# Loads of 102 and 72 rows padded on the host to 112 and 80 rows, in a kernel of attention and two feed-forward layers on one core

## The chip, the core and the metric

One core of a Trainium2 chip. Time is device time in microseconds of one launch; smaller is better. Layout work on the host (the function `laid_out`) is outside of the time. Engines: TensorE (PE), VectorE (DVE), ScalarE (ACT), GpSimd (POOL) and SyncE (SP), which issues the DMAs.

## What is computed

```python
q, k, v: (4, 8, 576, 64)          # batch, heads, positions, head size
q_d, k_d, v_d = means of q, k, v over groups of 4 positions     # 144 groups
out_up  = repeat(softmax(q_d @ k_d.T / 8) @ v_d, 4)             # "pair" attention
out_loc = softmax(q @ k.T / 8, where |i - j| < 4) @ v           # local attention
x = (out_up + out_loc) as (2304, 512)
x = relu(x @ w_in) ** 2 @ w_out                                 # 512 -> 2048 -> 512
x = softplus(x @ w_in2) @ w_out2                                # 512 -> 2048 -> 512
```

All in float32. The matrix products of the two layers are done as three products each, with every operand split into a rounded high part and the rest.

## The kernel before

The first layer runs over 8 tiles of 288 tokens (half a batch item each), the second over 6 tiles of 384 tokens. Each tile goes through 16 chunks of 128 hidden units. Attention for tile T + 1 is done beside the matrix products of tile T. Two kinds: the pair attention, in 16 steps of two heads each (`pool_q`, `pool_k`, `pool_v`, `pair_scores` and so on), and the local attention as products on GpSimd (`score_mult` line 373, `value_mult` line 419) summed on VectorE (`score_sum` line 380, `value_sum` line 430).

Tile 0 has no tile before it to hide behind. Its local attention is done with matmuls in the functions named `first_`, over blocks of `BQ` = 96 queries against `BK` = 102 keys and values, for four head pairs j = 0 to 3, together with the first four steps of the pair attention. For a head pair j TensorE does `first_sums` (line 251, sums over groups of 4 positions of q and k), `first_scores` (lines 266 and 271), `first_turn` (line 314), `pair_turn` (line 562), `first_x` (lines 339, 344 and 348) and `pair_scores` (line 515); it does the sums and scores of j before the turns and values of j - 1. VectorE's order is written out by hand (from line 960): `first_max`, `pair_max`, `pool_v(0)`, `first_norm`, `pair_norm`, and then for each j the maximum of j, the copy of the turned block j - 1, `first_norm` of j, the split of x, `pair_up`, `pool_v(j)`, `pair_max(j)`, some `score_sum`, `pair_norm(j)`. So VectorE comes to `first_norm(0)` only behind `pool_v(0)`, which waits for a load. ScalarE does the exponentials (lines 294 and 538) and the copy of the turned pair block (line 571).

The two loads that the change touches:

- `v_first` (line 720) brings the values for the blocks of tile 0 into `v0[0:BK]`: 102 rows of 6144 bytes, 612 KB, issued once. `first_x` reads it at line 339.
- `v_grp` (lines 687 and 711) brings the values of one step of the pair attention: `GH` = 72 rows of 4096 bytes, 288 KB, 16 times. The first four go to `vg0` (line 78), the others one after the other to `vg` (line 115). `pool_v` (line 488) sums groups of 4 positions, and waits for the load (`first_vg[n]` or `v_grp_loaded`).

Every other load has 128 rows. All loads are issued by SyncE on one queue, in a fixed order from line 718. At the start none of them waits until `weight_load` of chunk 10 (line 740), which stands behind `x0_ready` and `up_ready`, the end of tile 0's attention:

```python
            first_load(0)
            first_load(1)
            sp.dma_start(v0[0:BK], v_first).then_inc(v0_loaded, 16)
            first_load_v(0)
            first_load_v(1)
            first_load(2)
            local_load_qk(1)
            weight_load(sp, 0, w1)
```

`first_load(j)` is two loads of 288 KB (`kg0` and `qg0`, j), `local_load_qk` is `kt` with 960 KB and `qt` with 576 KB, a `weight_load` (line 664) is 512 KB.

In memory `vg0` lies in the place of later chunks of `w_hi`, which are written only when the attention of tile 0 is done; `v0` has room for 128 rows, and `vg` and the three buffers behind it have places of their own in each partition.

Of the kernel before, what the change touches and what calls it, by code (L numbers as in the profile page):

```python
# [15 lines left out]
B, H, S, D = 4, 8, 576, 64  # L16
DM, FF = 512, 2048
FACTOR = 4
# [12 lines left out]
KC = DM // P  # L31
FC = FF // P
G = S // FACTOR
GH = G // 2
# [4 lines left out]
BQ = 96  # L39
NB = NT // BQ  # L40
BK = BQ + 2 * HALO
BK_AT = tuple(max(0, BQ * i - HALO) for i in range(NB))


def build(nc, q_loc, k_loc, v_loc, v_first, q_grp, k_grp, v_grp, w1, w2, out):
    with ExitStack() as ctx:
        def sem(name):
            return ctx.enter_context(nc.semaphore(name))
# [5 lines left out]
        def at(name, offset, shape, dt=F32):  # L54
            size = 1
            for n in shape[1:]:
                size *= n
            assert offset + size <= total, (name, offset, size, total)
            return nc.alloc_sbuf_tensor_at(name, shape, dt, offset=base + 4 * offset)
# [3 lines left out]
        def sb(name, shape, dt=F32):  # L63
            size = 1
            for n in shape[1:]:
                size *= n
            here = used[0]
            used[0] += (size + 7) // 8 * 8
            return at(name, here, shape, dt)
# [5 lines left out]
        FIRST_HELD = 7  # L75
        qg0 = at("qg0", FIRST_HELD * 2 * DM, [P, KC, S])
        kg0 = at("kg0", FIRST_HELD * 2 * DM + KC * S, [P, KC, S])
        vg0 = at("vg0", FIRST_HELD * 2 * DM + 2 * KC * S, [GH, KC, 2 * 2 * D, FACTOR])
        assert FIRST_HELD * 2 * DM + 2 * KC * S + KC * 2 * 2 * D * FACTOR <= FC * 2 * DM

        LATE = 10
        used[0] = (FC + LATE) * 2 * DM
        p0 = sb("p0", [P, 2, 2, NB, BK])
        pT0 = sb("pT0", [P, 2, 2, NT])
        v0 = sb("v0", [P, NB, H * D])
        mask0 = sb("mask0", [P, NB, BK])
        qk0 = sb("qk0", [P, KC, 2, G])
# [24 lines left out]
        up = sb("up", [P, KC, G])  # L112
        qg = sb("qg", [P, S])
        kg = sb("kg", [P, S])
        vg = sb("vg", [GH, 2 * 2 * D, FACTOR])
        qp = sb("qp", [P, G])
        kp = sb("kp", [P, G])
        vd = sb("vd", [GH, 2, 2, D])
# [37 lines left out]
        v0_loaded = sem("v0_loaded")  # L156
# [82 lines left out]
        def first_banks(j):  # L239
            return psum[2 * (j % 2)], psum[2 * (j % 2) + 1]  # L240
# [19 lines left out]
        def first_scores(pe, j):  # L260
            if j >= 2:
                pe.wait_ge(pT0_copied, 2 * (j - 1))
            for i in range(NB):
                for e in range(2):
                    r = slice(D * e, D * e + D)
                    nc.tensor.matmul(first_banks(j)[e][0:BQ, BK * i:BK * i + BK], qg0[r, j, BQ * i:BQ * i + BQ],
                                     kg0[r, j, BK_AT[i]:BK_AT[i] + BK], start=(i == 0), stop=False)
            if j == 0:
                pe.wait_ge(mask0_done, 2)
            for e in range(2):  # L270
                last = nc.tensor.matmul(first_banks(j)[e][0:BQ, 0:NB * BK], ident[0:BQ, 0:BQ],
                                        mask0[0:BQ].rearrange("p i k -> p (i k)"), start=False, stop=True)
            last.then_inc(s0_ready, 1)

        def first_view(j, e):
            return first_banks(j)[e][0:BQ, 0:NB * BK].rearrange("p (i k) -> p i k", i=NB)

# [210 lines left out]
        def pool_v(dve, n):  # L488
            if n < KC:
                dve.wait_ge(first_vg[n], 16)  # L490
                vs = vg0[:, n]
            else:
                dve.wait_ge(v_grp_loaded, 16 * (n - KC + 1))
                vs = vg[:]
            if n:
                dve.wait_ge(up_ps, n)
            nc.vector.tensor_reduce(vd[:].rearrange("g m h d -> g (m h d)"), vs, AX_X, ALU.add).then_inc(v_pooled, 1)
# [183 lines left out]
        def _(sp):  # L681
            def first_load(j):
                sp.dma_start(kg0[:, j], k_grp[0, j]).then_inc(first_qk[j], 16)
                sp.dma_start(qg0[:, j], q_grp[0, j]).then_inc(first_qk[j], 16)

            def first_load_v(j):
                sp.dma_start(vg0[:, j], v_grp[0, j]).then_inc(first_vg[j], 16)
# [29 lines left out]

            first_load(0)
            first_load(1)
            sp.dma_start(v0[0:BK], v_first).then_inc(v0_loaded, 16)  # L720
            first_load_v(0)
            first_load_v(1)
            first_load(2)
# [73 lines left out]
        def _(pool):  # L797
# [8 lines left out]
            for i in range(NB):  # L806
                near = BK_AT[i] - BQ * i
                last = nc.gpsimd.affine_select(out=mask0[0:BQ, i], in_=mask0[0:BQ, i], compare_op=ALU.is_ge,
# [5 lines left out]
            for i in range(NB):  # L814
                near = BK_AT[i] - BQ * i
                last = nc.gpsimd.affine_select(out=mask0[0:BQ, i], in_=mask0[0:BQ, i], compare_op=ALU.is_ge,
# [143 lines left out]
        def _(dve):  # L960

            first_max(dve, 0)
            pair_max(dve, 0)
            pool_v(dve, 0)
            first_norm(dve, 0)
            pair_norm(dve, 0)
            for j in range(1, KC):
                first_max(dve, j)
                first_turn_copy(dve, j - 1)
                first_norm(dve, j)  # L970
                first_split_lo(dve, j - 1)
                pair_up(dve, j - 1)
                pool_v(dve, j)
                pair_max(dve, j)
                for i in ((), (0,), (1, 2))[j - 1]:
                    score_sum(dve, 1, i)
                pair_norm(dve, j)
# [8 lines left out]
            def slot(T):  # L986
                A, C, A_next = (4, 5, 6) if T == 0 else (2 * T + 4, 2 * T + 5, 2 * T + 6)
                local = T < TILES - 1
                for s in range(FC):
# [38 lines left out]
                    if T == 0:  # L1028
                        if s == 0:
                            pool_v(dve, A)  # L1030
# [181 lines left out]
def laid_out(q, k, v, w_in1, w_out1, w_in2, w_out2):  # L1212
    import numpy as np


    at = np.arange(2)[:, None, None] * NT + np.arange(NC)[None, :, None] * CT + np.arange(CW)
    wide = ((0, 0), (0, 0), (HALO, HALO), (0, 0))

    def chunks(a):
        return a.reshape(B, KC, 2, 2, NC, -1, D).transpose(0, 3, 1, 4, 2, 5, 6)  # L1220

    q_loc = chunks(q).reshape(TILES, P, 2, CT, D)
    k_loc = chunks(np.pad(k, wide)[:, :, at]).reshape(TILES, P, 2, CW, D)
    v_loc = chunks(np.pad(v, wide)[:, :, at]).swapaxes(5, 6).reshape(TILES, P, 2, D, CW)
    first = np.asarray(BK_AT)[:, None] + np.arange(BK)
    v_first = v[0][:, first].transpose(2, 1, 0, 3).reshape(BK, NB, H * D)
    q_grp = q.swapaxes(2, 3).reshape(B, KC, P, S)
    k_grp = k.swapaxes(2, 3).reshape(B, KC, P, S)
    v_grp = v.reshape(B, KC, 2, 2, GH, FACTOR, D).transpose(0, 1, 4, 3, 2, 6, 5).reshape(B, KC, GH, 4 * D, FACTOR)

    def chunked(w_in, w_out):
        a = w_in.reshape(KC, P, FC, P).transpose(2, 1, 0, 3).reshape(FC, P, DM)
        return np.concatenate([a, w_out.reshape(FC, P, DM)], axis=2)

    out = {"q_loc": q_loc, "k_loc": k_loc, "v_loc": v_loc, "v_first": v_first, "q_grp": q_grp, "k_grp": k_grp, "v_grp": v_grp,
           "w1": chunked(w_in1, w_out1), "w2": chunked(w_in2, w_out2)}
    return {name: np.ascontiguousarray(a) for name, a in out.items()}
# [17 lines left out]
```

## Time and profile before

| | us |
|---|---|
| three runs | 942.06, 946.60, 947.65 |
| median | 946.6 |
| the profiled execution, whole | 948.02 |
| its span in the trace | 946.1 |
| TensorE busy in it | 902.5 (95%) |
| VectorE, ScalarE, GpSimd busy | 606.3, 441.7, 321.4 |
| mean granted clock of TensorE | 0.978 of 2.4 GHz |

The profile is of one execution. Busy times are shares of the span; the engines overlap. The trace counts an engine as idle until an instruction starts, and names what released it. DMA share is the mean busy share of the core's 16 DMA engines, and can come out a little over 1. The page gives most kinds of load a median time from issue to landing; for `vg` and `v` it gives none.

### The profile page before, as it was taken

The numbers are of one execution on the slowest core, as the hardware profiler recorded it, in microseconds if no ns is written. First come the engines' busy times: TensorE is split into PE (matmuls) and PEld (weight loads), VectorE is DVE, ScalarE is ACT, GpSimd is POOL, SyncE is SP. The second block draws the span as 40 slices with busy tenths as digits, with TensorE's granted clock in tenths as the row PEclk, the third lists the DMA queues.
The fourth block names the chain that finished last, engine by engine and source line by source line (L and its number), as shares of the span: only waits on it lengthen the run. The fifth ranks groups of instructions, "written<-read, shape, count | busy, mean of one in ns | idle before, by whom it ended". The sixth has DMA issues, their size and how long they took to land.

```text
span 946.1 us, 14913 instructions
## 1 busy us (share of the span) xinstructions
PE 902.5 (95%) x5767; PEld 841.2 (89%) x5767; DVE 606.3 (64%) x1069; ACT 441.7 (47%) x1077; POOL 321.4 (34%) x147
## 2 busy tenths in 40 slices
PE   7968779999999999999999799999999999999998
PEld 5768779999999999999989689899899998999997
DVE  2576756767667665655234477777776777777765
ACT  3557445463545545554456633533533534434433
POOL 2578967858596685857100000000000000000000
PEclk9979989999999999999999899999999999999999
DMA  9833204142312223100055310100200200100000
GB/s 246 294 139 130 80 1 143 68 130 80 131 59 89 76 68 105 43 26 1 2 170 155 112 37 1 43 26 1 67 1 1 68 1 1 67 1 1 34 1 34
DMA packets 24130, 64.56 MB, mean 68 GB/s; under 512 B 2454, under 2 KB 9622, under 8 KB 24060
## 3 DMA queue, kind: packets, MB, share of 16 engines
q1 hardware_dynamic: 24060, 63.62, 20.8%
q8 instruction: 45, 0.74, 0.3%
q14 instruction: 25, 0.20, 0.1%
HBM read 54.17 MB, written 9.44 MB: 67 GB/s over the span
## 4 chain that ended last, share of the span: by engine, by line
PE 83%; POOL 7%; DMA 3%; DVE 3%; issue 2%; ACT 1%; SPq 0%; POOLq 0%; ACTq 0%; DVEq 0%
PE bank L1172 21%; PE bank L1186 21%; PE bank L614 18%; PE bank L645 18%; POOL prod L373 3%; POOL w_lo L674 2%; POOL prod L419 2%; DMA vg<-in_v_grp 1%; DMA w_raw<-in_w 1%; PE bank L251 1%; PE bank L515 1%; PE bank L580 1%; PE bank L440 1%; PE bank L562 1%; DVE w_lo L674 1%
## 5 line engine op out<-in xcount | busy, mean ns | idle before, releaser
L614 PE MATMUL bank<-x_hi,w_hi 128*128 128x288 f32 x512 | 159.0, 311 | 14.0 <-DVE g_lo L634 6.5
L419 POOL TENSOR_TENSOR prod<-sc,vt 128x1344 f32<-128x1344 f32 x42 | 134.0, 3206 | 75.8 <-DVE sc L407 68.0
L614 PE MATMUL bank<-x_lo,w_hi 128*128 128x288 f32 x512 | 153.2, 299 | 0.0
L614 PE MATMUL bank<-x_hi,w_lo 128*128 128x288 f32 x512 | 153.1, 299 | 0.0
L645 PE MATMUL bank<-g_hi,w_hi 128*128 128x288 f32 x512 | 151.6, 296 | 0.0
L645 PE MATMUL bank<-g_hi,w_lo 128*128 128x288 f32 x512 | 151.5, 296 | 0.0
L645 PE MATMUL bank<-g_lo,w_hi 128*128 128x288 f32 x512 | 151.3, 296 | 0.0
L634 DVE TENSOR_TENSOR g_lo<-bank,g_hi 128x288 fp32r<-128x288 f32 x128 | 58.4, 456 | 142.2 <-ACT g_hi L629 142.1
L373 POOL TENSOR_TENSOR prod<-qt,kt 128x1344 f32<-128x1344 f32 x42 | 130.5, 3112 | 48.4 <-DVE sc L380 25.8
L926 ACT ACTIVATE sp_abs<-bank 128x384 f32<-128x384 f32 x96 | 47.1, 490 | 200.7 <-PE bank L1172 200.6
L1172 PE MATMUL bank<-x_hi,w_hi 128*128 128x384 f32 x384 | 130.6, 340 | 8.5 <-DVE x_lo L1081 6.4
L1172 PE MATMUL bank<-x_lo,w_hi 128*128 128x384 f32 x384 | 130.7, 340 | 0.0
L1172 PE MATMUL bank<-x_hi,w_lo 128*128 128x384 f32 x384 | 130.7, 340 | 0.0
L614 PEld LDWEIGHTS bank<-x_hi,w_hi 128*128 128x128 f32 x512 | 98.1, 192 | 20.3 <-issue 10.8
L1186 PE MATMUL bank<-w_hi,g_hi 128*128 128x512 f32 x288 | 114.6, 398 | 0.1
L1186 PE MATMUL bank<-w_hi,g_lo 128*128 128x512 f32 x288 | 114.1, 396 | 0.0
L1186 PE MATMUL bank<-w_lo,g_hi 128*128 128x512 f32 x288 | 113.7, 395 | 0.0
L624 ACT ACTIVATE relu<-bank 128x288 f32<-128x288 f32 x128 | 52.0, 406 | 114.6 <-PE bank L614 113.6
L614 PEld LDWEIGHTS bank<-x_lo,w_hi 128*128 128x128 f32 x512 | 98.5, 192 | 0.0
L614 PEld LDWEIGHTS bank<-x_hi,w_lo 128*128 128x128 f32 x512 | 98.4, 192 | 0.0
L645 PEld LDWEIGHTS bank<-g_hi,w_hi 128*128 128x128 f32 x512 | 96.9, 189 | 0.0
L645 PEld LDWEIGHTS bank<-g_lo,w_hi 128*128 128x128 f32 x512 | 96.9, 189 | 0.0
(101 smaller groups left out, 1617.8 us busy)
## 6 DMA issues: line engine op xcount, KB each, us to landing
w_raw<-in_w SPq DMA_DIRECT2D x32, 512.0 KB, 5.0
kt<-in_k_loc SPq DMA_DIRECT2D x7, 960.0 KB, 4.9
vt<-in_v_loc SPq DMA_DIRECT2D x7, 960.0 KB, 4.7
kg<-in_k_grp SPq DMA_DIRECT2D x16, 288.0 KB, 3.8
qg<-in_q_grp SPq DMA_DIRECT2D x16, 288.0 KB, 3.1
vg<-in_v_grp SPq DMA_DIRECT2D x16, 288.0 KB
x_scratch<-ys SPq DMA_DIRECT2D x32, 144.0 KB, 3.4
x_raw<-x_scratch SPq DMA_DIRECT2D x6, 768.0 KB, 4.9
```

The source lines that it names most:

```text
L251: last = nc.tensor.matmul(QK0[:, s * G:s * G + G], ident[:], g4[:, :, i], start=(i == 0), stop=(i == FACTOR - 1))
L373: nc.gpsimd.tensor_tensor(dst, qb, win, ALU.mult).then_inc(prod_ready[m % 2], 1)
L419: nc.gpsimd.tensor_tensor(dst, pb, win, ALU.mult).then_inc(prod_ready[m % 2], 1)
L440: last = nc.tensor.transpose(t_ps[:, P * t:P * t + P], o[:, TC * c + t].rearrange("p h d -> p (h d)"), ident[:])
L614: last = nc.tensor.matmul(h_ps[f % 2][:, 0:NT], w[:, f, wc], x[:, T % 2, kc], start=(kc == 0 and i == 0), stop=(kc == KC - 1 and i == 2))
L624: nc.scalar.activation(relu[:], h, ACT.Relu).then_inc(relu_done, 1)
L634: nc.vector.tensor_tensor(g_lo[:, f % 2], h_ps[f % 2][:, 0:NT], g_hi[:, f % 2].bitcast(F32), ALU.subtract).then_inc(g_ready, 1)
L645: last = nc.tensor.matmul(y_ps[d][:, 0:NT], w[:, f, wc], g[:, f % 2], start=(f == 0 and i == 0), stop=(f == FC - 1 and i == 2))
L674: e.tensor_tensor(w_lo[:, f], w_raw[:, f], w_hi[:, f].bitcast(F32), ALU.subtract).then_inc(ready, 1)
L926: nc.scalar.activation(sp_abs[:, f % 2], h_ps[f % 2][:, 0:NT2], ACT.Abs).then_inc(abs_ready, 1)
L1172: last = nc.tensor.matmul(h_ps[f % 2][:, 0:NT2], w[:, f, wc], x[:, kc], start=(kc == 0 and j == 0), stop=(kc == KC - 1 and j == 2))
L1186: last = nc.tensor.matmul(y_ps[m][:], g[:, f % 2, gc], w[:, f, DM:2 * DM], start=(f == 0 and j == 0), stop=(f == FC - 1 and j == 2))
```

## The change

The host writes `v_first` with `BKR` = 112 rows and `v_grp` with `GHR` = 80 rows, the added rows zero. The buffers `vg0` and `vg` get 80 partitions, the loads copy all 112 or 80 rows, and `pool_v` reads the first 72 as before. `first_x` still reads rows 0 to 101 of `v0`. Nothing is added to or taken from any engine, and the order of the issues is the same.

```diff
--- before.py
+++ after.py
@@ -39,6 +39,9 @@
 BQ = 96
 NB = NT // BQ
 BK = BQ + 2 * HALO
+
+BKR = (BK + 15) // 16 * 16
+GHR = (GH + 15) // 16 * 16
 BK_AT = tuple(max(0, BQ * i - HALO) for i in range(NB))
 
 
@@ -75,7 +78,7 @@
         FIRST_HELD = 7
         qg0 = at("qg0", FIRST_HELD * 2 * DM, [P, KC, S])
         kg0 = at("kg0", FIRST_HELD * 2 * DM + KC * S, [P, KC, S])
-        vg0 = at("vg0", FIRST_HELD * 2 * DM + 2 * KC * S, [GH, KC, 2 * 2 * D, FACTOR])
+        vg0 = at("vg0", FIRST_HELD * 2 * DM + 2 * KC * S, [GHR, KC, 2 * 2 * D, FACTOR])
         assert FIRST_HELD * 2 * DM + 2 * KC * S + KC * 2 * 2 * D * FACTOR <= FC * 2 * DM
 
         LATE = 10
@@ -112,7 +115,7 @@
         up = sb("up", [P, KC, G])
         qg = sb("qg", [P, S])
         kg = sb("kg", [P, S])
-        vg = sb("vg", [GH, 2 * 2 * D, FACTOR])
+        vg = sb("vg", [GHR, 2 * 2 * D, FACTOR])
         qp = sb("qp", [P, G])
         kp = sb("kp", [P, G])
         vd = sb("vd", [GH, 2, 2, D])
@@ -488,10 +491,10 @@
         def pool_v(dve, n):
             if n < KC:
                 dve.wait_ge(first_vg[n], 16)
-                vs = vg0[:, n]
+                vs = vg0[0:GH, n]
             else:
                 dve.wait_ge(v_grp_loaded, 16 * (n - KC + 1))
-                vs = vg[:]
+                vs = vg[0:GH]
             if n:
                 dve.wait_ge(up_ps, n)
             nc.vector.tensor_reduce(vd[:].rearrange("g m h d -> g (m h d)"), vs, AX_X, ALU.add).then_inc(v_pooled, 1)
@@ -717,7 +720,7 @@
 
             first_load(0)
             first_load(1)
-            sp.dma_start(v0[0:BK], v_first).then_inc(v0_loaded, 16)
+            sp.dma_start(v0[0:BKR], v_first).then_inc(v0_loaded, 16)
             first_load_v(0)
             first_load_v(1)
             first_load(2)
@@ -1223,10 +1226,13 @@
     k_loc = chunks(np.pad(k, wide)[:, :, at]).reshape(TILES, P, 2, CW, D)
     v_loc = chunks(np.pad(v, wide)[:, :, at]).swapaxes(5, 6).reshape(TILES, P, 2, D, CW)
     first = np.asarray(BK_AT)[:, None] + np.arange(BK)
-    v_first = v[0][:, first].transpose(2, 1, 0, 3).reshape(BK, NB, H * D)
+    v_first = np.zeros((BKR, NB, H * D), v.dtype)
+    v_first[:BK] = v[0][:, first].transpose(2, 1, 0, 3).reshape(BK, NB, H * D)
     q_grp = q.swapaxes(2, 3).reshape(B, KC, P, S)
     k_grp = k.swapaxes(2, 3).reshape(B, KC, P, S)
-    v_grp = v.reshape(B, KC, 2, 2, GH, FACTOR, D).transpose(0, 1, 4, 3, 2, 6, 5).reshape(B, KC, GH, 4 * D, FACTOR)
+    v_grp = np.zeros((B, KC, GHR, 4 * D, FACTOR), v.dtype)
+    halves = v.reshape(B, KC, 2, 2, GH, FACTOR, D).transpose(0, 1, 4, 3, 2, 6, 5)
+    v_grp[:, :, :GH] = halves.reshape(B, KC, GH, 4 * D, FACTOR)
 
     def chunked(w_in, w_out):
         a = w_in.reshape(KC, P, FC, P).transpose(2, 1, 0, 3).reshape(FC, P, DM)
```

## Rows read from the trace of the kernel before

**Rows 1.** The page, part 4, share of the chain that ended last by engine

```profile
PE 83%; POOL 7%; DMA 3%; DVE 3%; issue 2%; ACT 1%; SPq 0%; POOLq 0%; ACTq 0%; DVEq 0%
```

**Rows 2.** The chain of waits, 0 to 140 us: start us, us, what

```profile
3.02 13.79 DMA vg<-in_v_grp
...
21.56 1.23 PE bank L339 x12
...
30.73 0.70 PE bank L266 x12
...
32.67 0.86 DVE mx L283 x2
...
34.47 0.72 PE bank L339 x12
...
41.32 0.70 PE bank L266 x12
...
52.45 1.46 POOL prod L373
...
131.09 3.27 PE bank L614 x12
```

**Rows 3.** Timeline, 4 to 31 us: start us, us, engine, line, operation; in brackets idle before it

```profile
4.44 2.37 PE L251 MATMUL bank<-qg,ident 128*128 128x144 f32 x8 [4.44 <-DMA qg<-in_q_grp]
...
14.01 0.21 ACT L298 ACTIVATE sm<-sm 96x6 f32<-96x6 f32 x1
...
16.30 1.27 PE L271 MATMUL bank<-mask,ident 96*96 96x306 f32 x4
16.83 1.22 DVE L497 TENSOR_REDUCE vd<-vg 72x256 f32<-72x1024 f32 x1 [4.45 <-DMA vg<-in_v_grp]
...
19.09 0.70 PE L314 MATMUL bank<-ident,p 96*102 96x96 f32 x6 [1.52 <-DVE p L308]
...
19.89 0.84 DVE L283 TENSOR_REDUCE mx<-bank 96x3 f32<-96x306 f32 x2
...
20.03 0.69 PE L562 MATMUL bank<-ident,pd 72*72 72x72 f32 x8 [0.24 <-DVE pd L553]
...
20.66 0.81 DVE L323 COPY pT<-bank 102x288 f32<-102x288 f32 x2
20.76 0.70 ACT L571 ACTIVATE pdT<-bank 72x288 f32<-72x288 f32 x2 [4.33 <-PE bank L562]
...
21.36 0.20 ACT L289 ACTIVATE nb<-mx 96x6 f32<-96x6 f32 x1
...
21.56 1.23 PE L339 MATMUL bank<-pT,v 102*64 102x96 f32 x12 [0.84 <-DVE pT L323]
...
25.23 0.41 ACT L354 ACTIVATE x_hi<-bank 128x288 fp32r<-128x288 f32 x1 [1.34 <-PE bank L348]
...
30.42 0.82 DVE L553 SCALAR_TENSOR_TENSOR pd<-bank,dsm 72x288 f32<-72x288 f32 x2
```

**Rows 4.** Stretches: length, busy PE, PEld, DVE, ACT, POOL; PEclk, DMA share, GB/s

```profile
0.00:10.00 10.00, 5.56 (x30) 4.88 (x31) 0.00 (x0) 1.69 (x2) 5.33 (x22) 1.00 0.80 208
10.00:17.00 7.00, 7.00 (x42) 4.94 (x41) 1.75 (x5) 4.61 (x25) 0.00 (x0) 1.00 1.01 223
17.00:21.00 4.00, 1.97 (x17) 1.09 (x15) 3.93 (x10) 0.24 (x1) 0.00 (x0) 1.00 1.02 379
21.00:28.00 7.00, 6.44 (x43) 5.09 (x44) 3.84 (x10) 3.24 (x17) 3.00 (x1) 0.52 1.03 291
28.00:52.00 24.00, 18.66 (x165) 14.16 (x164) 14.60 (x33) 14.20 (x64) 10.78 (x5) 1.00 0.71 238
...
130.00:137.00 7.00, 5.91 (x24) 5.92 (x25) 0.00 (x0) 0.83 (x2) 3.22 (x5) 0.54 0.00 0
```

**Rows 5.** The first load of w_raw: its issue and its time to landing

```profile
L664 SPq DMA_DIRECT2D w_raw<-in_w x1: 667/667/667, 6.3 to 6.3; - x1
...
DMA to landing us min/median/max: 20.1/20.1/20.1
```

## The prediction

> **What bounds the kernel now.** I read the page first, then the chain of waits from the start to 140 us, then the timeline of the first 22 us, the time to landing of single transfers, and the bytes moved per stretch. The chain that ended last is 83% TensorE [rows 1]. The change touches loads alone, so what counts is where that chain runs through a load. It does so heavily in one place: at 3.02 us it stands 13.79 us on a `vg` load (first group of `v_grp`, 72 rows), and the pooling that reads it starts at 16.83 [rows 2]. From there it goes over VectorE, TensorE and ScalarE to the GpSimd products at 52.45, stays on GpSimd until 131.09, where TensorE takes up the second tile, and further on it is TensorE for the most part (its 83%). So a gain in the first 50 us has a path to the end: GpSimd's products from 52.45 are released by a VectorE sum that stands behind the last of the opening attention, and the late weight loads wait for that attention too.
>
> In the timeline the pooling at 16.83 had been waited for 4.45 us by VectorE, which had had nothing to do since 12.4 [rows 3]. The softmax sums that VectorE wants next were there at about 14.2 (ScalarE's 14.01 plus 0.21 [rows 3]).
>
> **Why that load is late.** SyncE issues everything on one queue. Up to and with the first `vg` stand four `kg`/`qg` loads, `v_first` and `vg`: 4 x 288 + 612 + 288 = 2052 KB, 2.10 MB (the sizes are in the description of the kernel). The core moved 10 us x 208 GB/s = 2.08 MB by 10.0 us and 7 x 223 = 1.56 MB more by 17.0 [rows 4], yet `vg` landed at 3.02 + 13.79 = 16.81 [rows 2], by when some 3.6 MB had moved. Bytes issued behind it had overtaken it: some of the DMA engines were behind the others. The backlog stays: the first weight load, issued at 6.3, has 4964 KB = 5.08 MB up to and with itself; this much had moved by 21 us (2.08 + 1.56 + 4 x 0.379 = 5.16 MB [rows 4]), but it landed 20.1 us after its issue, at 26.4 [rows 5].
>
> The Trainium skill (DMA: Bandwidth & Descriptors, section "Why a DMA increments its semaphore by 16 and not by 1") says how many engines a copy uses: the largest number up to 16 that divides the outermost size. By that rule 102 rows go over 6 engines, 72 over 12, and 112 and 80 over all 16; the busiest engine's share of `v_first` falls from 17 rows to 7 and that of a `vg` from 6 to 5. By that rule the trace agrees, in so far as bytes overtake; no row shows the engines one by one. With the rule the sum below stands; without it (a copy spread evenly whatever its rows) the change would be worth what the rival of the full DMA engines gives.
>
> **The change, part by part.** It adds and removes no instruction; the same DMAs are issued in the same order behind the same waits, and the readers take the same 102 or 72 rows.
>
> 1. *More bytes.* `v_first` 60 KB more, each of the 16 `vg` 32 KB: 572 KB over the program. Up to the first `vg` 92 KB = 0.094 MB, at 223 GB/s 0.4 us. In the first 52 us 60 + 5 x 32 = 220 KB = 0.225 MB, 1.0 us of DMA time at that pace, while DMA is busy 0.71 of 28 to 52 us [rows 4], so it ends earlier or later without a reader. Later loads have no wait on the chain. I take 0; bounds 0 and +1.0.
>
> 2. *When `vg` lands.* Below: in order of bytes, 2.20 MB moved, at 10.5 us. Above: as now, 16.8. The value I take is 10.5 to 13, because the bytes of all the others moved at that pace.
>
> 3. *What it is worth in the first head pair.* It isn't 4.45 us, since TensorE is late next. It computes without a gap from 4.44 to 17.57 (16.30 + 1.27, the mask of the second score block), and only then the turn of the first block may start. From there: the turn 0.70 and the pair turn 0.69 make 18.96 to 19.0, ScalarE copies `pdT` in 0.70, so `first_x` (line 339) starts near 19.8; VectorE's maximum and copy (0.84 + 0.81 after 17.6) end by 19.3 beside it [rows 3]. It starts at 21.56 now: -1.75 us. VectorE must have `vg` pooled in time for this only: 17.57 less 0.85 for the `p` product, less the reciprocal and 1.22 of pooling leaves until some 15.3 for the landing. So anything from 10.5 to 15 gives the same.
>
> 4. *TensorE's clock.* The granted clock was 1.00 in 10 to 17 us and 0.52 in 21 to 28 (2.4 GHz, then almost wholly 1.2) [rows 4]. Before the fall TensorE had waited 1.52 and 0.24 us for `p` and `pd` and 0.84 for `pT` [rows 3], with one more wait before the pair turn. With step 3 only the last remains. In the next head pair, which does the same work with shorter waits, the clock stood at 1.00 (28 to 52 us [rows 4]). I take it that the fall goes: from the start of line 339 to that of line 266 it took 30.73 - 21.56 = 9.17 us at the low clock, and 41.32 - 34.47 = 6.85 one head pair later at the high one [rows 2]: -2.3. Bounds 0 and -2.3.
>
> 5. *What is late next.* With both, TensorE ends the third block's scores 4.1 us earlier. VectorE and ScalarE gain less: their softmax of the second block starts at 19.8 in place of 21.36 (-1.56) and runs at its own pace, but for ScalarE's 1.34 us of waiting for `first_x`, of which some 0.8 go (TensorE's share of step 4 that lies ahead of it is a little over half). So the pair normalisation ends about 2.4 us earlier, at 28.9 in place of 30.42 + 0.82 = 31.24 [rows 3]. The next maximum started at 32.67 [rows 2] for TensorE's sake; now it starts behind the normalisation, at 28.9: -3.8. The loads of the third and fourth head pair are in by then with their own margin.
>
> 6. *From there to the end.* Everything up to the product at 52.45 follows VectorE, TensorE and ScalarE, so it shifts by 3.8. So do the weight loads that wait for it, GpSimd's chain and TensorE's start at 131.09. GpSimd could begin its first two products before 25 us, as `qt` lands earlier, but it then waits for VectorE's sums in any case: 0.
>
> Sum: -1.75 - 2.3 + 0.25 for the side that gains less = -3.8. The profiled execution took 948.02 (span 946.1 and 1.9 around it), 1.4 over the median of 946.6. It would become 944.2, and the median 942.8.
>
> **The rivals.**
>
> *The clock falls all the same*, as it goes by more than those waits. Then steps 1 to 3 only, -1.75: 944.9. For it: TensorE still waits nearly 0.8 us before line 339, right where it fell. Against: the same wait a head pair later was no harm.
>
> *One fall more goes or shortens.* The stretch 130 to 137 us stands at 0.54 with 5.91 us of TensorE work [rows 4]; at the full clock that work would take half, so up to 2.9 us. With the shift the phase of these falls moves: 942.8 - 2.9 = 939.9. Against: the wait for GpSimd before 131.09 stays.
>
> *The DMA engines are full anyway.* Their mean busy share is 1.01 to 1.03 from 10 to 28 us [rows 4]; if this is real, there is no idle engine for the rows to move to, and the change only adds its bytes: `vg` lands where it did, plus 0.4 us: 947.0. Against: the overtaking, and 379 GB/s in 17 to 21 against 223 before, at the same share.
>
> *The first scores start later.* This is the one that ends slower. The first matmul waits at 4.44 us for a `qg` load [rows 3], with `v_first` and two `vg` issued right behind the first head pairs' loads. Spread over all engines, they compete on every engine with what is still landing. Behind this wait TensorE is dense up to 17.57, so each microsecond is one for all. The price is at most the time of these 1188 KB (1.22 MB) at 223 GB/s, 5.5 us; against it stand the 1.75 of step 3, so it decides from 1.75 on. With 2.5 to 5.5 it ends 0.7 to 3.7 over; the middle is 948.8. Against: they are issued behind, and so far the first loads landed in the order of their bytes.
>
> **How the numbers follow.** Chances: forecast 0.50, clock falls all the same 0.19, one fall more goes 0.13, DMA full anyway 0.12, first scores later 0.06. Predicted is the forecast's 942.8. The three runs of before lie from 942.06 to 947.65, so each case has about 2 us on either side. From 938.6 to 947.4 the range holds the forecast and the clock cases and half of those that change nothing. A measurement of this kernel tells about 1% (9.5 us) from no change. Faster by more than that (under 937.1) needs the whole gain and two falls of the clock more: 0.05. Slower by more than it has no mechanism that I can price: 0.02. Within 1%: 0.93.
>
> **What would show it.** The page should give a time to landing for `vg` and `v` if all their parts now report as those of the full loads do. VectorE's wait for `vg` should be gone or short and pooling start between 12.4 and 13; `first_x` should start at 19.8; the granted clock in 19 to 26 us be 1.00; the first weight load land near 21; the product that starts at 52.45 start near 48.7, and TensorE's second tile near 127.3. After 200 us the rows should be as before. It is wrong if pooling starts earlier and `first_x` doesn't, if the low clock moves into a later stretch with as much work, or if TensorE's first matmul comes later than 4.44.

## The result, and the profile after

The changed kernel takes 940.96 us (median of 20 runs, 940.12 to 947.98) and the kernel before 945.6 (median of 20, 941.34 to 952.63). The ratio is 0.996, 95% interval 0.9942 to 0.9979: a gain of 0.4%, which so many runs tell from nothing, though it is far below 1%. (The quotient of the two medians is 0.995; the ratio and its interval are the figures that count.) The forecast was 942.8 against 946.6, the same ratio. The profiled execution took 945.08, 2.94 under that of before.

The page of the changed kernel, from its parts 1, 4 and 6:

```profile
span 943.2 us, 14913 instructions
...
PE 84%; POOL 6%; DVE 4%; issue 2%; DMA 2%; ACT 2%; SPq 0%; POOLq 0%; DVEq 0%; ACTq 0%
...
vg<-in_v_grp SPq DMA_DIRECT2D x16, 320.0 KB, 3.4
```

`vg` now has a time from issue to landing like the loads of 128 rows. The changed kernel has three lines more above this place, so line 339 is now 342, 251 is 254, 266 is 269, 373 is 376, 497 is 500 and 674 is 677.

The timeline of the changed kernel, 4 to 30 us, with the lines that answer to [rows 3]:

```profile
4.68 2.37 PE L254 MATMUL bank<-qg,ident 128*128 128x144 f32 x8 [4.68 <-DMA qg<-in_q_grp]
...
9.03 1.22 PE L269 MATMUL bank<-kg,qg 64*96 64x102 f32 x12
...
13.00 1.21 DVE L500 TENSOR_REDUCE vd<-vg 72x256 f32<-72x1024 f32 x1
...
17.00 1.27 PE L274 MATMUL bank<-mask,ident 96*96 96x306 f32 x4
...
18.10 0.66 PE L317 MATMUL bank<-ident,p 96*102 96x96 f32 x6
...
18.60 0.67 PE L565 MATMUL bank<-ident,pd 72*72 72x72 f32 x8
...
19.30 0.70 ACT L574 ACTIVATE pdT<-bank 72x288 f32<-72x288 f32 x2 [2.18 <-PE bank L565]
...
20.10 0.72 PE L342 MATMUL bank<-pT,v 102*64 102x96 f32 x12 [0.84 <-DVE pT L326]
...
26.88 0.77 PE L269 MATMUL bank<-kg,qg 64*96 64x102 f32 x12
...
28.20 0.82 DVE L556 SCALAR_TENSOR_TENSOR pd<-bank,dsm 72x288 f32<-72x288 f32 x2
```

The pooling at 13.00 has nothing in brackets: VectorE comes from its maximum of the pair scores and finds `vg` there, where it had waited 4.45 us. `first_x` starts at 20.10 in place of 21.56. In front of it the rows read in the order that the prediction has: scores of the second block to 18.27 (17.00 + 1.27), the turn, the pair turn, the copy of `pdT`, line 342.

The stretches, columns as in [rows 4]:

```profile
0.00:10.00 10.00, 5.32 (x28) 5.04 (x28) 0.00 (x0) 1.70 (x2) 5.31 (x22) 1.00 0.80 219
10.00:17.00 7.00, 7.00 (x47) 4.92 (x43) 3.89 (x9) 4.49 (x25) 0.00 (x0) 1.00 1.02 332
17.00:21.00 4.00, 3.16 (x36) 2.54 (x36) 2.44 (x7) 1.79 (x9) 2.06 (x1) 1.00 1.04 366
21.00:28.00 7.00, 7.00 (x54) 5.26 (x51) 3.41 (x9) 3.70 (x21) 4.00 (x2) 1.00 1.02 314
28.00:52.00 24.00, 15.90 (x150) 12.24 (x148) 18.04 (x39) 14.02 (x59) 11.03 (x5) 0.91 0.59 206
```

The granted clock is 1.00 from 21 to 28 us, in place of 0.52, and 332 GB/s moved in 10 to 17 us, in place of 223, at the same DMA share of 1.0. So that share does not tell how much the engines move; it was no evidence that no engine had room. The 0.91 from 28 to 52 us is not a new fall: before, the clock stood at 0.51 from 52 to 66 us, and now at 0.67, so the fall that was there begins some 4 us earlier, like all that stands around it. The first load of `w_raw`, as in [rows 5]:

```profile
L667 SPq DMA_DIRECT2D w_raw<-in_w x1: 432/432/432, 7.2 to 7.2; - x1
...
DMA to landing us min/median/max: 13.0/13.0/13.0
```

It was issued at 7.2 and landed at 20.2, in place of 26.4. The bytes up to and with it are 5.08 MB plus 60 + 64 KB of padding = 5.21 MB; 2.19 + 2.32 + 1.9 x 0.366 = 5.2 MB had moved by 18.9 us, so it landed 1.3 us behind its turn, in place of 5.6.

The chain of waits, with the lines that answer to [rows 2]:

```profile
29.02 0.77 DVE mx L286 x2
...
30.69 0.72 PE bank L342 x12
...
48.67 1.46 POOL prod L376
...
115.49 3.22 PE bank L617 x12
```

The maximum of the third block takes over the chain at 29.02 (was 32.67; in the timeline it starts at 28.93), GpSimd's product at 48.67 (was 52.45): 3.78 us earlier, 3.8 in the forecast. Then something new: the chain leaves GpSimd at 102 us, and TensorE takes up the second tile at 131.42, no earlier than the 131.09 of before. From the timeline:

```profile
131.42 0.37 PE L617 MATMUL bank<-x_hi,w_hi 128*128 128x288 f32 x1 [3.15 <-POOL x_lo L472]
```

The gain of the opening had been lost on the way. Where it went is a subject of the later experiments.

### The profile page after: what moved, and what is told of

It reads as the page before. It is cut to its first block, busy times and chain, and to the rows that moved or that the text cites. A ratio compares the mean times of both kernels' runs of the same rounds, so it can differ in the third digit from the quotient of the medians.

```text
span 943.2 us, 14913 instructions
## 1 busy us (share of the span) xinstructions
PE 899.4 (95%) x5767; PEld 839.3 (89%) x5767; DVE 611.8 (65%) x1069; ACT 441.6 (47%) x1077; POOL 320.4 (34%) x147
## 4 chain that ended last, share of the span: by engine, by line
PE 84%; POOL 6%; DVE 4%; issue 2%; DMA 2%; ACT 2%; SPq 0%; POOLq 0%; DVEq 0%; ACTq 0%
PE bank L1175 22%; PE bank L1189 21%; PE bank L617 18%; PE bank L648 18%; POOL w_lo L677 2%; POOL prod L422 2%; POOL prod L376 2%; DMA w_raw<-in_w 1%; PE bank L254 1%; DVE w_lo L677 1%; PE bank L518 1%; PE bank L583 1%; PE bank L565 1%; PE bank L443 1%; POOL x_lo L472 1%
```

## The experiments

All ratios are to the kernel before, which was run again beside each group: its median was 944.29 beside the first four kernels, 945.26 beside the next four and 944.96 beside the last four. The theory: one load whose row count can be dealt to only a few DMA engines keeps those behind; a `vg` load queued on them holds VectorE, this delays `first_x` and lowers TensorE's clock. The rows under each are its timeline: `pool_v(0)` on VectorE, and the first matmuls of `first_x`.

**Only `v_first` padded.**

```diff
-GHR = (GH + 15) // 16 * 16
+GHR = GH
```

> The changed kernel with v_grp back at 72 rows; only v_first has 112. Theory (the backlog is that of v_first's few DMA engines): the first vg lands at 13 us or before, VectorE does not wait for it long, first_x starts at 20.1 as in the changed kernel, ratio to before 0.996. Rival (both paddings are needed, or the effect is vg's own): vg lands at 16 or later and the ratio is 0.999 to 1.000.

941.23 us (12 runs), ratio 0.9973, interval 0.9953 to 0.9993.

```profile
13.40 1.20 DVE L500 TENSOR_REDUCE vd<-vg 72x256 f32<-72x1024 f32 x1
...
20.51 0.72 PE L342 MATMUL bank<-pT,v 102*64 102x96 f32 x12 [0.84 <-DVE pT L326]
```

As the theory said: padding the 612 KB load alone clears the way for a `vg` of 72 rows. The first matmul came at 5.09 here, so everything up to `first_x` lies 0.4 us behind the changed kernel's.

**Only `v_grp` padded.**

```diff
-BKR = (BK + 15) // 16 * 16
+BKR = BK
```

> The changed kernel with v_first back at 102 rows; only v_grp has 80. Theory: the engines that carry v_first are still behind, the first vg lands at 15.5 to 16.5, first_x starts 0.3 to 1 us before the 21.56 of before, the clock falls as before; ratio 0.998 to 1.001. Rival: as good as both paddings, first_x at 20.1 and 0.996.

944.88 us (12 runs), ratio 0.9998, interval 0.998 to 1.0016.

```profile
17.15 1.22 DVE L500 TENSOR_REDUCE vd<-vg 72x256 f32<-72x1024 f32 x1 [4.13 <-DMA vg<-in_v_grp]
...
22.31 1.23 PE L342 MATMUL bank<-pT,v 102*64 102x96 f32 x12 [0.84 <-DVE pT L326]
```

The pooling starts no earlier than before. That `vg` would land by 16.5 at the latest and `first_x` still gain 0.3 to 1 us was a miss: `first_x` starts 0.75 later, 0.3 of it with `vg`. The clock fell as expected (0.50 from 21 to 28 us in this profile). The 16 transfers of `v_grp` did not need the change.

**105 rows, and 106.** 105 is 15 x 7, 106 is 2 x 53.

```diff
-BKR = (BK + 15) // 16 * 16
+BKR = 105
```

> The changed kernel with v_first padded to 105 rows in place of 112 (v_grp at 80). Theory (a copy is split by the largest divisor up to 16 of its rows: 105 = 15 x 7, so the busiest engine has 7 rows as with 112): the same as the changed kernel, vg landing within 0.7 us of its, ratio 0.996. Rival (only a multiple of 16 is split well): vg lands later than 15 and the time is that of before.

942.14 us (12 runs), ratio 0.9982, interval 0.9966 to 0.9998. The same edit with 106:

> The changed kernel with v_first padded to 106 rows (v_grp at 80); 106 = 2 x 53. Theory of the divisor: two engines carry all of v_first, 326 KB each, so the first vg lands at 21 to 30 us, first_x starts 4.7 us behind it at the earliest, and the time is 5 to 14 us above that of before. Rival (rows hardly matter, bytes do): as the changed kernel, 941 to 945.

957.34 us (2 runs), ratio 1.0134, interval 1.0101 to 1.0167. First 105, then 106 rows:

```profile
12.70 1.22 DVE L500 TENSOR_REDUCE vd<-vg 72x256 f32<-72x1024 f32 x1
...
19.79 0.72 PE L342 MATMUL bank<-pT,v 102*64 102x96 f32 x12 [0.84 <-DVE pT L326]
```

```profile
28.55 1.22 DVE L500 TENSOR_REDUCE vd<-vg 72x256 f32<-72x1024 f32 x1 [16.22 <-DMA vg<-in_v_grp]
...
33.81 1.23 PE L342 MATMUL bank<-pT,v 102*64 102x96 f32 x12 [0.84 <-DVE pT L326]
```

One row more, 6 KB of 630, makes VectorE wait 16.22 us and costs 15 us in the median. So it is neither the bytes nor the multiple of 16 that counts: with 105 rows VectorE waits as little for `vg` as with 112, and with 106 far longer than with 102. This bears out the rule that the prediction cites from the Trainium skill (DMA: Bandwidth & Descriptors, section "Why a DMA increments its semaphore by 16 and not by 1") for 102, 105, 106 and 112 rows, by the time at which `vg` is there; no row shows the engines one by one.

**The wait taken from VectorE in another way.** The kernel before, loads untouched:

```diff
             pair_max(dve, 0)
-            pool_v(dve, 0)
             first_norm(dve, 0)
             pair_norm(dve, 0)
+            pool_v(dve, 0)
```

> The kernel before with pool_v(0) moved behind pair_norm(0) on VectorE; the loads are as before. Theory (the whole gain of the change is that VectorE isn't held at its first normalisation): vg still lands near 16.8, but first_x starts at 20.0 to 20.3, the granted clock is 1.00 from 21 to 28 us, ratio 0.996 as with the change. Rival (the evened queue helps further on too, by the weights and qt that land 5 us earlier): first_x as said, but the ratio is 0.998 or more.

942.48 us (12 runs), ratio 0.998, interval 0.9953 to 1.0007: not told apart from either. Seven of its runs lie at 941.0 to 942.8 and five at 946.1 to 949.4.

```profile
17.32 1.22 DVE L497 TENSOR_REDUCE vd<-vg 72x256 f32<-72x1024 f32 x1
...
20.09 0.72 PE L339 MATMUL bank<-pT,v 102*64 102x96 f32 x12 [1.47 <-DVE pT L323]
```

The loads are as before: `qt` releases GpSimd's first product at 25.47 (25.00 before, 18.94 with the change). `vg` itself is no longer waited for, as the pooling at 17.32 stands behind the normalisations, and `first_x` is as early as with the change. Expected was a clock of 1.00 from 21 to 28 us; it was 0.76, so part of the low stretch remained. This profile (946.23) also shows the loss between 105 and 131 us that is told of below. In the opening the lateness of the load mattered mostly by VectorE's order. Whether the loads that come earlier add something of their own is left open by these intervals.

**TensorE's wait filled.** The kernel before with useless matmuls ahead of the first turn:

```diff
         def first_turn(pe, j):
+            if j == 0:
+                for _ in range(6):
+                    nc.tensor.matmul(X0[:, 0:P], ident[:], ident[:], start=True, stop=True)
             pe.wait_ge(p0_ready, 2 * j + 2)
```

> The kernel before with six matmuls of the identity by itself into bank 5 ahead of the first turn of head pair 0 (extra work, nothing of the result is changed), so that TensorE's wait of 1.5 us is filled; the loads are as before. Theory: vg lands as before and first_x starts at 21.5, but the granted clock stays at 1.00 from 21 to 28 us, which is worth the 2.3 us by which the low clock stretched lines 339 to 251: ratio 0.9976. Rival: the clock falls all the same and the ratio is 1.000.

944.0 us (12 runs), ratio 0.9985, interval 0.996 to 1.001. The time is inconclusive; the trace isn't. Its timeline and its stretch from 21 to 28 us:

```profile
17.82 1.22 DVE L500 TENSOR_REDUCE vd<-vg 72x256 f32<-72x1024 f32 x1 [5.42 <-DMA vg<-in_v_grp]
...
22.55 0.72 PE L342 MATMUL bank<-pT,v 102*64 102x96 f32 x12 [0.84 <-DVE pT L326]
...
33.14 0.72 PE L342 MATMUL bank<-pT,v 102*64 102x96 f32 x12 [0.84 <-DVE pT L326]
```

```profile
21.00:28.00 7.00, 6.14 (x56) 4.94 (x57) 4.52 (x12) 3.36 (x17) 1.92 (x1) 1.00 1.04 302
```

VectorE waits for `vg` even 1.0 us longer than before, and `first_x` starts that much later (22.55; 21.5 was expected), but the clock stays at 1.00, and from one `first_x` to the next it takes 33.14 - 22.55 = 10.59 us, in place of 34.47 - 21.56 = 12.91 [rows 2]: the 2.3 us of step 4, measured by themselves. So in this profile the idle time of TensorE is what the fall hung on, and the price stands.

**The landing put off on purpose**, in two sizes, in the changed kernel:

```diff
-            first_load_v(0)
-            first_load_v(1)
             first_load(2)
+            first_load_v(0)
+            first_load_v(1)
             local_load_qk(1)
```

> The changed kernel with the first two vg loads issued behind the third head pair's loads. By order of bytes the first vg lands 2.6 us later, near 14.5 to 15. Theory (until some 15.8 us a landing costs nothing, since TensorE's scores of the second head pair end at 18.2): VectorE waits 1 to 2 us, first_x stays at 20.1, ratio to before 0.996. Rival (each microsecond that VectorE waits counts): 2 us above the changed kernel.

943.06 us (12 runs), ratio 0.9959, interval 0.9939 to 0.998. With the two loads behind `local_load_qk(1)` as well:

> The changed kernel with the first two vg loads issued behind the third head pair's loads and kt and qt. By order of bytes the first vg then lands when 5.0 MB less the weight have moved, at 18 to 19 us. Theory (the landing costs nothing until some 15.8 us, then one for one): first_x starts at 22.5 to 24 and the time is 2 to 4 us above the changed kernel, more if the clock falls. Rival (the wait isn't what counts): as the changed kernel.

946.35 us (12 runs), ratio 1.0005, interval 0.9981 to 1.0028. First behind the third pair's loads, then behind `kt` and `qt`:

```profile
13.96 1.22 DVE L500 TENSOR_REDUCE vd<-vg 72x256 f32<-72x1024 f32 x1 [1.61 <-DMA vg<-in_v_grp]
...
19.38 0.72 PE L342 MATMUL bank<-pT,v 102*64 102x96 f32 x12 [0.84 <-DVE pT L326]
```

```profile
17.25 1.22 DVE L500 TENSOR_REDUCE vd<-vg 72x256 f32<-72x1024 f32 x1 [4.76 <-DMA vg<-in_v_grp]
...
22.50 1.23 PE L342 MATMUL bank<-pT,v 102*64 102x96 f32 x12 [0.84 <-DVE pT L326]
```

VectorE waits 1.61 us and `first_x` is not late at all; it waits 4.76 us and `first_x` is at 22.50, the clock is down (0.50 from 21 to 28 us), and the whole gain is gone, though the queue is as even as with the change. That is the slack of step 3 from both sides.

**Where the opening's gain went.** VectorE's third `w_lo` split, for chunk 13, took 3.23 us in the profile of before and 9.22 in that of the changed kernel. GpSimd's next two products took 7.09 in the profile of before and 6.08 in the other. The timelines, first of before, then of after (each VectorE, then GpSimd):

```profile
108.89 3.23 DVE L674 TENSOR_TENSOR w_lo<-w_raw,w_hi 128x1024 fp32r<-128x1024 f32 x1
```

```profile
111.00 7.09 POOL L373 TENSOR_TENSOR prod<-qt,kt 128x1344 f32<-128x1344 f32 x2
```

```profile
105.09 9.22 DVE L677 TENSOR_TENSOR w_lo<-w_raw,w_hi 128x1024 fp32r<-128x1024 f32 x1
```

```profile
102.50 4.75 POOL L677 TENSOR_TENSOR w_lo<-w_raw,w_hi 128x1024 fp32r<-128x1024 f32 x2
107.16 6.08 POOL L376 TENSOR_TENSOR prod<-qt,kt 128x1344 f32<-128x1344 f32 x2
116.95 3.08 POOL L376 TENSOR_TENSOR prod<-qt,kt 128x1344 f32<-128x1344 f32 x1 [3.71 <-DVE sc L383]
```

In the first, VectorE's split ends beside the first product, which is stretched by 1.0 us. In the second it ends only at 114.31, 1.1 us after both products are done; the third product then waits 3.71 us for a sum that stands behind the split on VectorE. Most of such a split is waiting: in the second layer, where GpSimd is idle, the same instruction takes 1.23 us each of 16 times. The first of them, in the profile of before:

```profile
483.56 1.23 DVE L674 TENSOR_TENSOR w_lo<-w_raw,w_hi 128x1024 fp32r<-128x1024 f32 x1 [5.70 <-ACT w_hi L670]
```

The Trainium skill (SBUF — State Buffer, section "SBUF: two separate sides") says that a VectorE instruction with two inputs in SBUF and a GpSimd instruction that reads SBUF exclude each other for the whole instruction. By that rule the traces agree, in both forms; that GpSimd can keep its turn over several instructions is what the second form adds. So this is a race: the same instructions in the same order, and chance in the timing decides which engine gets its turn first. The changed kernel was run again:

> The changed kernel again, unaltered, for a second profile. In its first profile (945.08) VectorE's third w_lo split took 9.22 us, against 3.2 in eight others, and GpSimd lost 3.7 us behind it. Theory (this is a race that the same code wins or loses from run to run, and the loser is some 4 us slower): runs fall near 941 and near 944.5; if this profile is near 941, its split takes 3.2 us and TensorE's second tile starts near 127.3. Rival (the split is always 9.2 in the changed kernel): 9.2 again at whatever time.

942.25 us (12 runs, 939.47 to 945.63), ratio 0.9971, interval 0.9947 to 0.9995. The profiled execution was one of 944.13, and had it again:

```profile
104.75 9.24 DVE L677 TENSOR_TENSOR w_lo<-w_raw,w_hi 128x1024 fp32r<-128x1024 f32 x1
```

The single profile can't tell the theory from its rival, but the next kernel can, as it takes the race away (the added line makes GpSimd wait for VectorE's third split before its products for tile 2):

```diff
+            pool.wait_ge(w_lo_dve, len(LO_DVE))
             for i in range(NPROD):
                 score_mult(pool, 2, i)
```

> The changed kernel with one wait more on GpSimd: its first product for tile 2 waits until VectorE's third w_lo split is done. Theory of the race: the split takes 3.2 us at most in every run, the product that was stretched to 4.0 beside it takes 3.1, so the wait costs nothing; nearly all runs at 940 to 942, few near 944.5; ratio to before 0.995. Rival (the wait costs GpSimd its 1 us, and the slow runs have another cause): median 1 us above the changed kernel, as many runs near 944.5.

940.15 us (12 runs), ratio 0.9963, interval 0.9944 to 0.9982. All twelve lie between 939.52 and 941.74; with the race, in the same rounds, five of twelve were over 943. The ratios and their intervals overlap, so it is this spread that tells the two apart, and not the ratio. VectorE, GpSimd, and TensorE's first matmul of the second tile:

```profile
104.47 3.23 DVE L677 TENSOR_TENSOR w_lo<-w_raw,w_hi 128x1024 fp32r<-128x1024 f32 x1
```

```profile
107.77 12.20 POOL L376 TENSOR_TENSOR prod<-qt,kt 128x1344 f32<-128x1344 f32 x4 [1.16 <-DVE w_lo L677]
```

```profile
126.86 0.58 PE L617 MATMUL bank<-x_hi,w_hi 128*128 128x288 f32 x1 [5.09 <-POOL x_lo L472]
```

The split takes 3.23 us, the wait is 1.16, and the four products behind it take 12.20, none of them stretched. TensorE's second tile starts at 126.86, in place of 131.09 before: of the 4.4 us that the opening gained in this profile (GpSimd's product at 48.08), 4.2 arrive here.

**Two further steps on this version.** The order of the loads from above, with the wait:

> The same with the first two vg loads issued behind the third head pair's loads. In single profiles the first matmul started at 4.40 us so and at 4.68 in the changed kernel, and first_x at 19.4 against 20.1. Theory (fewer transfers beside the first ones let TensorE start earlier): 0.3 to 0.7 us below the version with the wait alone, ratio 0.9945. Rival (first_x differs by chance from run to run): the same within 0.3 us.

940.83 us (12 runs), ratio 0.9977, interval 0.9958 to 0.9995: no gain over the wait alone. One of its runs took 944.22, so the wait does not remove every slow run. The first matmul starts at 4.38 here, and at 4.43 to 5.09 in the five profiles with an evened `v_first` and `vg` right behind it (4.68, 4.71 and 4.43 with the very same loads), so the order may be worth some 0.3 us at the start; the times don't show it. And on top of it VectorE's sums of tile 1 one head pair earlier:

```diff
-                for i in ((), (0,), (1, 2))[j - 1]:
+                for i in ((0,), (1,), (2, 3))[j - 1]:
...
             first_turn_copy(dve, KC - 1)
-            score_sum(dve, 1, 3)
```

> The same again, with VectorE's first four score sums one head pair earlier, which the evened queue allows: kt and qt land at 18.9 in place of 25.0, so the first product is there at 22. GpSimd's fourth product, which starts at 48 us in the others, should start near 42.5; its next split then waits for ScalarE's w_hi, so the chain gains about 1.6 us: ratio 0.993. Rival (the additional sums push VectorE's normalisations and so TensorE): no gain or up to 1.5 us lost.

940.17 us (12 runs), ratio 0.9964, interval 0.9934 to 0.9994: the same, with one run at 947.86. GpSimd's fourth product does start at 41.9 us (48.1 with the wait alone), but what follows still waits for other things, and by its first product for tile 2 it is 0.4 us ahead of the kernel with the wait alone. Taken together, 2 of the 36 runs with the wait were over 943, and 11 of the 32 of the changed kernel without it. The best version is the changed kernel with the one wait: its median is no more than 1 to 2 us lower, but its runs spread over 2.2 us.

## Why the prediction was right, and where it wasn't

- *What bounds, and why `vg` is late.* Right. 106 rows against 105, and the padding of `v_first` alone, show the row count of `v_first` as the cause, and its uneven dealing to the engines, by the cited rule, as what fits all four counts. Counting bytes gave the landing well: at the latest 13, measured 3.1 + 9.4 = 12.5.
- *Step 1, more bytes.* Right at 0 as far as the rows show: the 220 KB more are moved by 52 us with room left (DMA share 0.59 from 28 to 52 us), and `vg` and the first weight load land earlier in spite of them.
- *Step 3, `first_x`.* -1.75 forecast, -1.46 measured, and this closeness is partly luck: two errors nearly cancel. TensorE started 0.24 us later and lost 0.46 among its first scores (9.03, 1.22 us for line 269), so the second block's scores ended at 18.27 and not 17.57. Against this, from there to `first_x` it took 1.83 us and not the 2.23 of the forecast, as the turn starts at 18.10 and the pair turn ends at 19.27, 1.17 us for the two in place of 1.39, and the rest of the allowance was not needed either.
- *Step 4, the clock.* Right in kind and size: from line 342 to line 269 it took 26.88 - 20.10 = 6.78 us in place of 9.17, and the filled wait shows the 2.3 by themselves.
- *Step 5.* -3.8 forecast for the next maximum, -3.65 measured in the chain (32.67 to 29.02), -3.74 in the timeline. The pair normalisation before it ends at 29.02 (28.20 + 0.82), forecast 28.9.
- *Step 6, from there to the end.* Right to the product at 48.67. Beyond it the step was too simple. It took everything to shift, while between 105 and 131 us stands a race that is worth about 4 us at that place and is won or lost from run to run; the step put it at nothing. In the profile it was lost: TensorE's second tile starts at 131.42 in place of the 127.3 forecast. That this execution was still 2.94 us faster came from later on, most of it from the stretch 480 to 560 us. First before, then after, then the kernel with only `v_grp` padded:

```profile
480.00:560.00 80.00, 68.79 (x423) 65.45 (x422) 41.77 (x66) 43.03 (x81) 0.00 (x0) 0.91 0.40 125
```

```profile
480.00:560.00 80.00, 68.55 (x436) 65.33 (x435) 43.61 (x69) 43.81 (x83) 0.00 (x0) 0.96 0.41 124
```

```profile
480.00:560.00 80.00, 69.09 (x438) 65.79 (x437) 43.54 (x69) 43.73 (x83) 0.00 (x0) 0.96 0.40 125
```

The clock stood at 0.91, 0.96 and 0.96. Over 80 us that is worth up to 4.0 us, for which the change has no mechanism: the clock is at 0.94 to 0.96 there in all thirteen profiles other than that of before. That goes for the third row's too, whose opening gained nothing and which at 945.20 is 2.82 us under the profile of before all the same. So the two profiled executions differ by the right amount for the wrong reasons, and that is luck; it is the medians, and the version without the race, that bear the forecast out. That the ratio agrees to the third digit is luck too, given an interval of 0.9942 to 0.9979.
- *The rivals.* That the clock falls all the same didn't happen in the changed kernel's profile. One fall more going or shortening: from 130 to 137 us the clock stood at 0.76 in place of 0.54, but it was down in two stretches where it had been at 1.00 (0.79 from 88 to 96 us, 0.66 from 110 to 120, the latter beside the lost race). In the first the chain is GpSimd's, so it cost nothing there. On balance these leave no clear gain. The first scores did start later: the first matmul came at 4.68, which the prediction had named as a sign of being wrong, and the second block's scores were 0.7 us late, and 0.1 to 1.1 in the other four profiles with an evened `v_first` and `vg` right behind it. It was too small to cancel the gain. That DMA was full anyway is refuted by 332 GB/s in place of 223. The one profile of the kernel before is of 948.02 us, while its shortest runs took 941; the race was won in it (the split took 3.23 us), so that is not what goes better in those; part of it is the clock from 480 to 560 us, and the rest stays open.

## What to carry to other kernels

Look at the row count of each load on a queue that something waits for: here the counts 102 and 106 delayed not only that load but those behind it (`vg`, the first weights), and a few rows of padding cured it. But ask first where the waiting engine stands: here 1.6 us of waiting were free and 4.8 cost everything, and moving one instruction on VectorE brought `first_x` forward just as well, though its time (0.998) is not told apart from either kernel's. And a gain in an opening arrives at the end only through each race between GpSimd and VectorE in between: a lost one took back about 4 us, as much as the opening had gained, and one wait that fixes their order cost nothing that the rows show. Last, before a difference between two single profiles is put down to a change, look whether the clock differs in stretches that the change doesn't touch.

## What the runs showed of the hardware that was not expected

- VectorE's subtraction of 128x1024 float32 took 1.23 us with GpSimd idle, and 1.93, 3.23 or 9.2 beside it. Beside it, it ended about 1.1 us after GpSimd came to the end of an instruction or of several; how many differs from run to run: 3 of 11 profiles without the wait have the 9.2 us (both of the changed kernel and the one with the pooling moved). GpSimd's product beside it took 4.0 in place of 3.1 us.
- One row of 6 KB more than 105 in one load made 15 us.
- The DMA share was 1.0 with 223 GB/s and with 379, so it does not tell how much the engines move.
